# An attention and feed-forward chain on one core: new orders inside the pipeline steps, and parked scores made earlier

## What was changed

Nothing is computed differently. The tables and the orders change:

- `AHEAD`: the sixteen parked scores are made in steps -2 to 3 (4, 1, 3, 3, 3, 2 of them) instead of -2 to 4 (3, 3, 2, 2, 2, 2, 2). `W_IN_AT`, `W_OUT_AT` and `LOADS_AT` are set anew.
- ScalarE and TensorE get an `early_step` for steps before 5. GpSimd keeps its `step` there.
- ScalarE, `step`: `evict_turned(output, 1)` goes ahead of `exp(chain, 0)`, `evict_y` to the end. `turn_step`: `copy_scores` goes behind `relu(chain, 0)`, ahead of the eviction of x; `evict_turned(output, 1)` right behind `relu(chain, 1)`.
- GpSimd, `step`: `mask(chain, 1)` ahead of `normalise`. `turn_step`: `lo_of_x` ahead of both masks.
- TensorE, `turn_step`: `turn(output, 1)` ahead of `turn_g`.
- VectorE: the reciprocal is computed behind round 3 of a ranking, not behind round 1.
- The end: half of a down product ahead of the last `turn_x`; the last of the first four turned blocks of y goes to bank O, not U, and no longer waits for U.

Other moved lines concern calls that never occur in the function they stand in: a turning step has no `denominator`, `normalise`, `evict_output` or `evict_y`, an ordinary step no `turn_x`, `evict_x_turn` or `lo_of_x`.

```diff
-AHEAD = {-2: [0, 1, 2], -1: [3, 4, 5], 0: [6, 7], 1: [8, 9], 2: [10, 11], 3: [12, 13], 4: [14, 15]}
-W_IN_AT = {-1: [0], 0: [1], 1: [2], 2: [3, 4], 3: [5], 4: [], 5: [6], 6: [7]}
-W_OUT_AT = {11: [0], 12: [1, 2], 13: [3], 14: [4, 5], 15: [6], 16: [7]}
-LOADS_AT = {-1: ["in1"], 0: ["in2"], 1: ["in3"], 2: ["out0"], 3: ["out1"], 4: ["out2"], 5: ["alpha","out3"]}
+AHEAD = {-2: [0, 1, 2, 3], -1: [4], 0: [5, 6, 7], 1: [8, 9, 10], 2: [11, 12, 13], 3: [14, 15], 4: []}
+W_IN_AT = {-1: [], 0: [0], 1: [1, 2], 2: [3, 4, 5], 3: [], 4: [], 5: [6], 6: [7]}
+W_OUT_AT = {11: [0, 1], 12: [2], 13: [3], 14: [4], 15: [5, 6], 16: [7]}
+LOADS_AT = {-1: ['in1'], 0: ['in2'], 1: ['in3', 'out0'], 5: ['alpha', 'out2', 'out3'], 6: ['out1']}
...
-        FIRST_Y = (1, 2, 3, U)
+        FIRST_Y = (1, 2, 3, O)
...
@@ GpSimd, step @@
                     mask(chain, 0)
+                if chain is not None:
+                    mask(chain, 1)
                 if finished is not None and finished.hp == PAIRS - 1:
                     normalise(finished)
-                if chain is not None:
-                    mask(chain, 1)
...
@@ GpSimd, turn_step @@
                     slope_and_sum(turning(i))
-                if chain is not None:
-                    mask(chain, 0)
                 if x_turn(i) is not None:
                     lo_of_x(x_turn(i))
...
+                if chain is not None:
+                    mask(chain, 0)
                 if chain is not None:
                     mask(chain, 1)
...
@@ ScalarE, step @@
                     copy_scores(score)
...
+                if output is not None:
+                    evict_turned(output, 1)
                 if chain is not None:
                     exp(chain, 0)
-                if y_evict(i) is not None:
-                    evict_y(y_evict(i))
                 if turning(i) is not None:
                     parts_of_g(turning(i))
-                if output is not None:
-                    evict_turned(output, 1)
                 if chain is not None:
                     exp(chain, 1)
...
                     hi_of_w_in(c)
+                if y_evict(i) is not None:
+                    evict_y(y_evict(i))
+
+            def early_step(i):
+                score, chain, output, finished = direct(i), pair(i + 1), pair(i), pair(i - 1)
+                ahead_now = AHEAD.get(i, [])
+                if score is not None:
+                    copy_scores(score)
+                if chain is not None:
+                    relu(chain, 0)
+                if output is not None:
+                    evict_turned(output, 0)
+                if chain is not None:
+                    relu(chain, 1)
+                for n in ahead_now[0:1]:
+                    keep_scores(n)
+                if chain is not None:
+                    exp(chain, 0)
+                for n in ahead_now[1:2]:
+                    keep_scores(n)
+                if finished is not None and finished.hp % 2:
+                    evict_output(finished)
+                if output is not None:
+                    evict_turned(output, 1)
+                for c in W_IN_AT.get(i, []):
+                    hi_of_w_in(c)
+                for n in ahead_now[2:]:
+                    keep_scores(n)
+                if chain is not None:
+                    exp(chain, 1)
...
@@ ScalarE, turn_step @@
                     relu(chain, 0)
+                if score is not None:
+                    copy_scores(score)
                 if x_turn(i) is not None:
                     evict_x_turn(x_turn(i))
                 if chain is not None:
                     relu(chain, 1)
...
-                if score is not None:
-                    copy_scores(score)
...
+                if output is not None:
+                    evict_turned(output, 1)
...
                 if chain is not None:
                     exp(chain, 0)
+                for c in W_IN_AT.get(i, []):
+                    hi_of_w_in(c)
...
                     parts_of_g(turning(i))
-                if output is not None:
-                    evict_turned(output, 1)
...
@@ ScalarE and TensorE @@
             for i in range(FIRST_STEP, LAST_STEP + 1):
-                if x_turn(i) is None:
+                if i < FIRST_UP:
+                    early_step(i)
+                elif x_turn(i) is None:
...
@@ VectorE, rank @@
-                    if r == 1 and output is not None and output.hp == PAIRS - 1:
+                    if r == 3 and output is not None and output.hp == PAIRS - 1:
...
@@ TensorE @@
+            def early_step(i):
+                output, finished = pair(i), pair(i - 1)
+                ahead_now = AHEAD.get(i, [])
+                if direct(i) is not None:
+                    score(direct(i))
+                if output is not None:
+                    turn(output, 0)
+                if finished is not None:
+                    times_v(finished)
+                for n in ahead_now[0:1]:
+                    score(pair(PARKED[n]))
+                for n in ahead_now[1:2]:
+                    score(pair(PARKED[n]))
+                if output is not None:
+                    turn(output, 1)
+                for n in ahead_now[2:]:
+                    score(pair(PARKED[n]))
...
@@ TensorE, turn_step @@
+                if output is not None:
+                    turn(output, 1)
                 if turning(i) is not None:
                     turn_g(turning(i))
-                if output is not None:
-                    turn(output, 1)
...
@@ TensorE, the end @@
-                if t == 0 and bank == U:
-                    pe.wait_ge(u_free, up_use(LAST_SEQ) + 1)
-                elif t:
+                if t:
                     pe.wait_ge(ylo_done, t * DC + k)
...
+            down_half(LAST_UP - 1, 0)
             turn_x(TILES - 1)
-            down(LAST_UP - 1)
+            down_half(LAST_UP - 1, 1)
             turn_g(LAST_UP)
```

More of the change, by code:

```diff
@@ L514, in step @@
                     lo_of_g(turning(i))
+                if x_turn(i) is not None:
+                    lo_of_x(x_turn(i))
             def turn_step(i):
@@ L519, in turn_step @@
                     bound(chain)
-                if output is not None and output.hp == PAIRS - 1:
-                    denominator(output)
                 if turning(i) is not None:
                     slope_and_sum(turning(i))
-                if chain is not None:
-                    mask(chain, 0)
                 if x_turn(i) is not None:
@@ L535, in turn_step @@
                     lo_of_w_out(c)
+                if output is not None and output.hp == PAIRS - 1:
+                    denominator(output)
                 if turning(i) is not None and turning(i) >= RAW:
@@ L681, in step @@
                     copy_scores(score)
-                for n in ahead_now[:1]:
+                for n in ahead_now[0:1]:
+                    keep_scores(n)
+                if x_turn(i) is not None:
+                    evict_x_turn(x_turn(i))
+                for n in ahead_now[1:2]:
[4 more added lines that the diff above has]
+                    exp(chain, 0)
+                if turning(i) is not None:
+                    parts_of_g(turning(i))
+                if chain is not None:
[18 more added lines that the diff above has]
+                for n in ahead_now[0:1]:
                     keep_scores(n)
@@ L711, in turn_step @@
                     relu(chain, 1)
-                if finished is not None and finished.hp % 2:
-                    evict_output(finished)
-                if score is not None:
-                    copy_scores(score)
-                for n in ahead_now[:1]:
+                if output is not None:
+                    evict_turned(output, 1)
+                for n in ahead_now[0:1]:
                     keep_scores(n)
@@ L719, in turn_step @@
                     hi_of_w_out(c)
+                if finished is not None and finished.hp % 2:
+                    evict_output(finished)
+                for n in ahead_now[1:2]:
+                    keep_scores(n)
                 if chain is not None:
                     exp(chain, 0)
+                for c in W_IN_AT.get(i, []):
+                    hi_of_w_in(c)
+                if turning(i) is not None:
+                    parts_of_g(turning(i))
+                if chain is not None:
+                    exp(chain, 1)
+                for n in ahead_now[2:]:
+                    keep_scores(n)
                 if y_evict(i) is not None:
                     evict_y(y_evict(i))
-                if turning(i) is not None:
-                    parts_of_g(turning(i))
-                if output is not None:
-                    evict_turned(output, 1)
-                if chain is not None:
-                    exp(chain, 1)
-                for n in ahead_now[1:]:
-                    keep_scores(n)
-                for c in W_IN_AT.get(i, []):
-                    hi_of_w_in(c)
             nc.scalar.dma_start(q_sb[:, 0, :], qT[0]).then_inc(q0_in, 16)
```

(6 more changed lines are left out.)

22 lines of the change are left out of this document (7 added, 15 removed).

## What the kernel has to compute

```
scores = scale * q k^T                     # 2 batches x 8 heads, 576 x 576, head_dim 64
kth    = 32nd largest of each row
attn   = softmax(where(scores >= kth, scores, -1e9));  x = attn v
h = x w_in;  g = max(h, 0) + alpha * min(h, 0);  y = g w_out       # 1152 tokens, 512 -> 2048 -> 512
a = y w_a;   b = y w_b;                          out = (a * b) w_o # 512 -> 1536 -> 512
```

## Where the time went without the edit

| | |
|---|---|
| median of 3 runs | 645.11 us (645.04 to 650.78) |
| the profiled execution | 645.51 us, its span 643.7 us |
| TensorE busy | 610.5 us, 95% |
| VectorE busy | 424.3 us, 66% |
| ScalarE busy | 352.4 us, 55% |
| GpSimd busy | 286.6 us, 45% |
| granted clock of TensorE, mean | 0.979 |

### Profiler output for the unedited kernel

How to read it: one execution, slowest core, us unless ns; L and a number is a source line. 1 busy time by engine, 2 the same in 40 slices (tenths; PEclk the granted TensorE clock), 3 DMA queues, 4 the chain that set the end, 5 groups by cost and what they waited for, 6 DMA issues and landing times.

```text
span 643.7 us, 10897 instructions
## 1 busy us (share of the span) xinstructions
PE 610.5 (95%) x4188; PEld 508.5 (79%) x4188; DVE 424.3 (66%) x848; ACT 352.4 (55%) x630; POOL 286.6 (45%) x281
## 2 busy tenths in 40 slices
PE   7778699999998999999998999999999999999998
PEld 6556477667676788878776878899999999999997
DVE  6999999999999999999999006554321122212111
ACT  4899876778876777877776644443222112121112
POOL 0546667759999897789868660000000000000000
PEclk8887889999999999999999999999999999999999
DMA  8998951251203422233340442820011000010001
GB/s 295 367 374 305 333 178 55 81 171 50 80 25 112 135 85 81 62 100 106 116 132 21 134 149 83 292 100 1 1 50 50 0 1 1 0 50 1 1 1 49
DMA packets 30930, 68.06 MB, mean 106 GB/s; under 512 B 2720, under 2 KB 7328, under 8 KB 30752
## 3 DMA queue, kind: packets, MB, share of 16 engines
q1 hardware_dynamic: 30736, 67.32, 31.6%
q10 hardware_dynamic: 144, 0.07, 0.0%
HBM read 53.22 MB, written 14.16 MB: 105 GB/s over the span
## 4 chain that ended last, share of the span: by engine, by line
PE 46%; DVE 41%; POOL 9%; issue 3%; ACT 0%; POOLq 0%; ACTq 0%
DVE top L806 20%; DVE work L814 19%; PE ps L1167 8%; PE ps L1165 8%; PE ps L1166 8%; PE ps L1179 4%; PE ps L1180 4%; PE ps L1178 4%; POOL wout_lo L448 3%; POOL p_sb L461 2%; PE ps L1059 2%; PE ps L1061 1%; PE ps L1060 1%; PE ps L1020 1%; POOL neg L484 1%
## 5 line engine op out<-in xcount | busy, mean ns | idle before, releaser
L806 DVE MAX8 top<-work 128x8 f32<-128x576 f32 x210 | 148.0, 747 | 0.0
L903 DVE TENSOR_TENSOR ab<-ps,a_sb 128x384 f32<-128x384 f32 x36 | 20.1, 558 | 134.3 <-PE ps L1167 134.3
L461 POOL TENSOR_TENSOR p_sb<-s_sb,p_sb 128x576 f32<-128x576 f32 x72 | 101.9, 1428 | 6.5 <-ACT p_sb L594 6.5
L814 DVE MATCH_REPLACE8 work<-top,work 128x576 f32<-128x576 f32 x140 | 103.0, 745 | 0.0
L1165 PE MATMUL ps<-y_parts,wab 128*128 128x384 f32 x288 | 97.2, 338 | 0.0
L1167 PE MATMUL ps<-y_parts,wab 128*128 128x384 f32 x288 | 96.6, 336 | 0.0
L1166 PE MATMUL ps<-y_parts,wab 128*128 128x384 f32 x288 | 96.4, 335 | 0.0
L600 ACT ACTIVATE p_sb<-p_sb,neg_max 128x576 f32<-128x576 f32 x72 | 56.1, 779 | 43.1 <-POOL p_sb L461 43.1
L1020 PE MATMUL ps<-win_hi,xT_parts 128*128 128x512 f32 x144 | 60.5, 420 | 7.6 <-POOL xT_parts L478 4.4
L594 ACT ACTIVATE p_sb<-s_sb,kth_big 128x576 f32<-128x576 f32 x72 | 55.1, 783 | 13.5 <-POOL neg_max L456 13.5
L775 ACT ACTIVATE ab_hi<-ab 128x384 fp32r<-128x384 f32 x36 | 18.9, 525 | 78.0 <-DVE ab L903 78.0
(11 more groups left out here) (108 smaller groups left out, 1379.4 us busy)
## 6 DMA issues: line engine op xcount, KB each, us to landing
v_sb<-in_v SPq DMA_DIRECT2D x36, 320.0 KB, 2.9
s_dram<-keep_sb SPq DMA_DIRECT2D x16, 576.0 KB, 4.8
s_sb<-s_dram SPq DMA_DIRECT2D x16, 576.0 KB, 3.8
k_sb<-in_kT SPq DMA_DIRECT2D x23, 288.0 KB, 4.2
win_raw<-in_w_in SPq DMA_DIRECT2D x4, 1024.0 KB, 8.0
wout_raw<-in_w_out SPq DMA_DIRECT2D x4, 1024.0 KB, 6.8
wab_raw<-in_w_a SPq DMA_DIRECT2D x8, 384.0 KB, 4.1
wab_raw<-in_w_b SPq DMA_DIRECT2D x8, 384.0 KB, 5.9
```

The source lines that it names most:

```text
L461: nc.gpsimd.tensor_tensor(p_sb[:, chain.par, c, :], s_sb[:, chain.slot, c, :], p_sb[:, chain.par, c, :], ALU.subtract).then_inc(masked, 1)
L806: largest = nc.vector.max(top32[:, pair.par, c, 8 * r:8 * r + 8], work[:, c, :] if r else s_sb[:, pair.slot, c, :])
L814: nc.vector.match_replace(work[:, c, :], top32[:, pair.par, c, 8 * r:8 * r + 8], work[:, c, :] if r else s_sb[:, pair.slot, c, :], -3.0e38)\
```

## Timing with the edit

The kernel needs nearly the same time, 0.32% less.

The changed kernel took 643.87 us (median of 20 runs, 643.45 to 646.09) beside 645.43 for the kernel before (20 runs): a ratio of 0.9968, 95% interval 0.9956 to 0.9981, some 2 us (1.56 between the medians). Forecast were 643.1 and a range of 641.7 to 645.6. The profiled execution took 643.86 us, its span is 642.1.

What follows compares the result with a forecast made beforehand. Time was taken as the ranking up to pair 33, plus GpSimd's queue in step 33, plus TensorE's rest. Terms -0.5 - 1.4 + 0.3 - 0.4 = -2.0 us took the median 645.11 to 643.1, range 641.7 to 645.6.

Steps and rivals of the forecast that it cites:

- Reciprocal, -0.5: VectorE's rankings: asking for the denominator later removes the one 0.50 us wait, so every later ranking starts 0.5 us sooner.
- Low part of x, -1.4: GpSimd in step 33: low part of x made ahead of both masks starts the up product 1.4 us sooner.
- Turned scores ahead of exp 0: ScalarE's order: evicting turned scores earlier removes 2.8 us of pT waits, in a stretch with slack; priced 0.
- what is late next, +0.3: Behind step 33: step 34's sum ready 357.2, TensorE there 357.0; y's eviction may hold a down product 0.1; together +0.3 us.
- Last bank, -0.4: End of the span: last first turned y in bank O skips its wait for U; only the turning itself gained, 0.4 us.
- Early steps, priced 0: Steps before 5: first up product 1.4 us later, swallowed by 3.2 us of slack at step 33, so 0 at the end.
- w_out table, priced 0: GpSimd, steps 12 to 17: eight 2.40 us parts as before; only the total up to the last lo_of_g counts, so 0.
- Rival A: TensorE is the bound throughout, so every wait of it counts: -6.5 us, 638.6 us; chance 3%.
- B: Step 33: GpSimd's queue isn't the gate, so only 0.5 and 0.4 us are gained: 644.2 us; chance 16%.
- C: Pair 21: late bounds from GpSimd's queue use up 2.4 us of cushion and stall VectorE 3.4 us: 646.5 us; chance 9%.
- E: Start: ScalarE, held by the save, feeds pair 2 late; beyond 3 us VectorE loses; 2 us stall gives 645.1; chance 4%.
- D: ScalarE's step behind turn 1 becomes the ring, 0.5 us a step for 14 steps: +3.8, 646.9 us; chance 9%.

Runs made afterwards that it cites:

- pT first: Kernel before with low part of x ahead of mask 0, reciprocal behind round 3, bank O, and second-half turned scores evicted ahead of exp 0: ratio 1.0023.
- the early steps of before: Kernel after with the old AHEAD, W_IN_AT and LOADS_AT and the old ScalarE and TensorE orders before step 5: ratio 0.9955, median 643.45 us.
- the kernel with mask 0 ahead: Kernel after with one thing undone: in turning steps GpSimd makes mask 0 ahead of the low part of x again; ratio 1.0028.
- the kernel with the output ahead of relu: Kernel after, early steps of before, slope, sum and low x ahead of bounds from step 31, output evicted ahead of relu 0 from step 34: 0.9959, 643.38 us.
- Its parent: Kernel after with early steps of before, slope, sum and low part of x ahead of bounds from step 31, x evicted ahead of relu 0: ratio 0.9959.
- slope first: Kernel after with slope, sum and low part of x ahead of the bounds from step 31, and x evicted ahead of relu 0: ratio 0.9983.

## Review

### Why the prediction was right, point by point

The time fell in the range, 0.8 us above the number, and the main mechanism is as told: ranking, then GpSimd's queue in step 33, then TensorE's rest. Of the 0.8 us, 0.3 is the median of the kernel before, 645.43 in 20 runs instead of 645.11 in 3. Its terms fared unequally.

That the sum came out is in part luck. The edits that have a price in it (reciprocal, low part of x, last bank) gave 0.9987 alone, 0.8 us, and 1.0023 with pT first, a loss. The other edits, all priced 0, bring what is missing: from 1.0023 to 0.9955 with the early steps of before, and from there the new early steps take 0.4 us (medians) to 0.8 us (ratios) back. Of these edits only the w_out table was run, in one company. The others (the copies of scores ahead of x, the eviction of y last, mask 1 ahead of normalising, turn 1 ahead of `turn_g`, the half down, the order of the early steps on ScalarE) were not run alone.

- **Reciprocal, -0.5:** right, 328.95 to 328.36.
- **Low part of x, -1.4:** right, 6.00 to 4.60; undone in the kernel after it is 1.37. Alone it is worth nothing.
- **Turned scores ahead of exp 0, priced 0 "in a stretch with slack":** wrong. The stretch with slack ends at step 33, and behind it this order is worth 1.2 us (294.0 to 292.8): it keeps the swap's gain. In the sum the fault doesn't show, since "what is late next, +0.3" is reckoned for the whole change, without a wait for pT. Ahead of step 33 this order was not free either (the three and pT first: 1.0023).
- **Last bank, -0.4 and half a down, 0:** the bank gave 0.3. The half down's 1.27 us and the 0.16 behind it became 0.62 for the sum and 0.66 for the low part of x, as forecast. The three and pT first, without the half down, have the same 292.8 us as the kernel after, which bears out the 0.
- **Early steps, priced 0:** mis-sized and, in its reason, wrong. The first up product is 5.3 us later, not 1.4. Where normalising goes was right (73.94 against 73.4), but the three w_in parts, 7.01 us, begin 3.5 us later than the two of before (62.78, 59.24) and push the bounds of step 4 from 64.30 to 69.87. TensorE's first turning of step 5 comes 4.54 us later (75.20, before 70.66), and 1.4 more go where TensorE then runs at half clock (below). Behind the turning of x 0.6 us come back, so the copy ahead of x adds nothing on balance. The slack of 3.2 us was reckoned at step 33 alone. The copies of direct scores, which VectorE reads at pairs 16 to 19, were not looked at, and there 3.56 us of cushion became 0.46. The kernel after stands on this floor. It can be the 0.4 us of the miss that the median of the kernel before leaves over; the runs do not settle it.
- **w_out table, priced 0:** wrong. The old one costs 1.9 us with the rest of the change in place. The prediction looked at the end of the parts, not at the copies beside them.

Rival A falls. The 95% that speaks for it is of the whole span. By stage, in the kernel before (columns as in the earlier trace rows), VectorE is the fuller engine up to 350 us (265.50 of 266 us, TensorE 257.35), and TensorE behind it:

```profile
84.00:350.00 266.00, 257.35 (x2103) 197.84 (x2101) 265.50 (x559) 199.17 (x376) 222.91 (x217) 1.00 0.31 91
350.00:643.00 293.00, 287.82 (x1590) 261.52 (x1590) 80.60 (x128) 88.98 (x163) 24.35 (x22) 1.00 0.15 53
```

638.6 did not come, and with the early steps of before TensorE starts its up products 3.56 us sooner, yet that of step 33 stays 4.62 us behind the ranking. B falls by the kernel with mask 0 ahead. C came near (0.56 us left at pair 21). E did not: ScalarE was held 1.54 us by the save at 18.50, but the copy for pair 2 ended at 22.99, 3.02 us ahead of its ranking at 26.01, the cover that the prediction gave it. D did not come: no wait for pT, and `turn_g` waits for GpSimd.

On TensorE's clock: the first up product, at half clock before, ran at the upper level (2.4 GHz) in the kernel after. The slow stretch is not gone, it lies ahead of it. The windows of the slow stretch and of the product (columns as in the earlier trace rows), then TensorE's first turning of step 5, after and before:

```profile
71.60:78.20 6.60, 4.56 (x44) 3.60 (x45) 6.60 (x13) 4.53 (x10) 3.76 (x5) 0.50 0.07 23
83.50:86.60 3.10, 3.04 (x14) 2.53 (x15) 3.10 (x7) 1.73 (x4) 2.95 (x4) 1.00 0.99 397
...
75.20 1.09 PE L1003 MATMUL ps<-ident,p_sb 128*128 128x128 f32 x4 [0.88 <-ACT pT L611]
```

```profile
70.66 0.63 PE L969 MATMUL ps<-ident,p_sb 128*128 128x128 f32 x4 [0.89 <-ACT pT L611]
```

The turning takes 1.09 us instead of 0.63, and the products with v behind it 2.31 (76.22 to 78.53) instead of 1.37: 1.4 us in all. The prediction had the slow stretch in the up product, where the kernel with the output ahead of relu has it, behind an idle time of 3.62 us:

```profile
78.60:84.10 5.50, 5.45 (x14) 4.21 (x15) 5.50 (x13) 2.58 (x5) 2.70 (x2) 0.51 1.03 410
```

Its parent ran the product in 3.00 us behind 3.54 us of idling, and slope first in 5.46 behind 2.52. The warning of the Trainium skill ("TensorE: Matmul & The Clock Gate", HAM oscillation) that idle gaps throttle TensorE agrees with the kernel before (idle 3.15 us ahead of the slow product) and the kernel after (idle 3.00 us, up to 71.75), not with that parent, whose granted clock stays 1.00. The 2.4 us between a slow and a fast product did not reach the rankings: they take 328.4 us in the kernel with the output first as in its parent.

### What to carry to other kernels

When one engine leads and a ring of others follows with slack, read the slack at every place where the ring feeds the leader, not only where it ends: here the copies of pairs 16 to 19 had 0.7 to 5 us, the end 3.2. A reordering that pulls one product forward is worth only what the next queue lets it keep, so undo and do its partners together. A table that was priced 0 was worth 1.9 us next to another new one, so reckon such tables together. And read the share of busy time by stage: over the whole span it points to TensorE, also for a stretch of 350 us whose time VectorE sets.

### What was not expected of the hardware

The ranking of pair 1 starts between 15.11 and 16.52 us in fourteen profiled executions, hardly by the kernel: the same kernel has 16.37 and 15.35. Where the rankings run through, that difference goes to the end whole (span less this start is 625.7 us in the kernel after and with the early steps of before), and it is as large as most of the terms weighed here. The traces show where it arises: in TensorE's first eight score products. In the kernel after, then in the same kernel again, TensorE and VectorE's first `max`, which waits for them:

```profile
3.91 3.35 PE L989 MATMUL ps<-k_sb,q_sb 64*128 64x320 f32 x8
6.23 0.77 DVE L864 MAX8 top<-ps 128x8 f32<-128x576 f32 x1 [5.24 <-PE ps L989]
...
3.91 2.31 PE L989 MATMUL ps<-k_sb,q_sb 64*128 64x320 f32 x8
5.20 0.77 DVE L864 MAX8 top<-ps 128x8 f32<-128x576 f32 x1 [4.20 <-PE ps L989]
```

They start at 3.91 us in both and take 1.04 us more in the first, which is the 1.02 us between 16.37 and 15.35. A single one lasts 0.63 to 0.90 us in the slow case and 0.38 to 0.55 in the fast one. That looks like TensorE's two clock levels, but the granted clock reads 1.00 for 3.5 to 7.0 us in both traces, so this is inferred from the durations. The times of the rankings themselves vary by 0.03 us in 328, where no wait is named.
